# Attention, routing, experts and MLP in one kernel: the attention calls of three engines written out in another order

### Which function is being tuned?

```python
def _attn_ref(q, k, v, a_re, a_im):          # B, H, S, D = 2, 8, 768, 48
    mag = np.sqrt(a_re * a_re + a_im * a_im)
    scale = np.minimum(mag, 0.999) / (mag + 1e-06)
    a_re_n, a_im_n = (a_re * scale, a_im * scale)
    for t in range(S):
        ar, ai = (a_re_n[:, :, t, :, None], a_im_n[:, :, t, :, None])
        new_re = ar * S_re - ai * S_im
        new_im = ar * S_im + ai * S_re
        kv = np.einsum('bhd,bhe->bhde', k[:, :, t], v[:, :, t])
        S_re, S_im = (new_re + kv, new_im)
        y[:, :, t] = np.einsum('bhd,bhde->bhe', q[:, :, t], S_re)
...
def _moe_ref(x, w_gate, w1, w2, capacity):   # N, D, E, F = 1536, 384, 8, 1024
    logits = x @ w_gate
    expert_idx = np.argmax(logits, axis=1)
...
    h = np.maximum(np.einsum('ecd,edf->ecf', disp, w1), 0.0)
    y = np.einsum('ecf,efd->ecd', h, w2)
...
def _moe2_ref(x, w_in, w_out, alpha):        # d_ff = 2048
    h = x @ w_in
    g = np.maximum(h, 0.0) + alpha * np.minimum(h, 0.0)
    return g @ w_out
```

### Which lines change?

The loops over steps are replaced by straight lists of calls on ScalarE, VectorE and TensorE. The calls do the same work. At the beginning block 0 goes through logarithms, inverses, correction, angle and sines by itself, with its sines ahead of block 1's exponentials; the third part's logarithms, inverses, correction and angle (frame 1's) come ahead of the first query copies on ScalarE; frame 2's logarithms to angle lie among the groups of frame 0 and the first of frame 1; and the row transposes and logits begin in frame 1. The state update of a group becomes a function of its own (`add_group`) and is placed apart from `apply_group`. Waits are added where an order was implied before. The order of frame 0 on each engine, and parts of the rest:

```diff
@@ -479,6 +477,7 @@
                 A(qT[:, g % 4, :], TRQ[0:DP, :], ACT.Copy).then_inc(q_out, 1)
 
             def k_evacuate(f, g):
+                act.wait_ge(transposed, 8 * f + (g + 1))
                 act.wait_ge(scored, KT_FREE + 8 * f + (g + 1 - 2))
                 A(kT[:, g % 2, :], TRK[0:DP, :], ACT.Copy).then_inc(k_out, 1)
 
...
@@ -493,54 +492,100 @@
 
 
             table(LOGS)
-            for n in range(2):
-                square(n)
-            for n in range(2):
-                logs(n)
-            for n in range(2):
-                inverses(n)
-            for n in range(2):
-                correction(n)
-            for n in range(2):
-                angle(n)
+            square(0)
+            logs(0)
+            square(1)
+            inverses(0)
             squares(2)
+            correction(0)
+            angle(0)
+            logs(1)
+            inverses(1)
             exps(0, 0)
+            correction(1)
+            sin_cos(0, 0)
+            angle(1)
+            logs(2)
+            inverses(2)
             exps(0, 1)
-            sin_cos(0, 0)
+            correction(2)
+            angle(2)
             sin_cos(0, 1)
-            for step in range(8 * NF + 3):
-                f, s = step // 8, step % 8
-                if f < NF and step >= 2:
-                    q_evacuate(f, s)
-                    if f >= 1:
-                        k_evacuate(f, s)
-                if step >= 4 and step % 2 == 0 and (s != 2 or f == 0):
-                    y_evacuate((step - 4) // 8, (step - 4) % 8 // 2)
-                if f >= 1 and s == 1:
-                    y_evacuate(f - 1, 3)
-                n = f + 2
-                if f + 1 < NF:
-                    if s == 0:
-                        logs(n)
-                    if s == 1:
-                        inverses(n)
-                    if s == 2:
-                        correction(n)
-                    if s == 3:
-                        angle(n)
-                        table(EXPS)
-                    if s == 4:
-                        exps(f + 1, 0)
-                        exps(f + 1, 1)
-                        table(TRIG)
-                    if s == 5 and n + 1 < PARTS:
-                        squares(n + 1)
-                    if s == 6:
-                        sin_cos(f + 1, 0)
-                    if s == 7:
-                        sin_cos(f + 1, 1)
-                for t in LOGITS_AT.get(step - 8 * (NF - 1), ()):
-                    xT_evacuate(t)
+            q_evacuate(0, 2)
+            exps(1, 0)
+            squares(3)
+            q_evacuate(0, 3)
+            exps(1, 1)
+            q_evacuate(0, 4)
+            y_evacuate(0, 0)
+            logs(3)
+            q_evacuate(0, 5)
+            sin_cos(1, 0)
+            q_evacuate(0, 6)
+            y_evacuate(0, 1)
+            q_evacuate(0, 7)
+            inverses(3)
+            q_evacuate(1, 0)
+            k_evacuate(1, 0)
+            correction(3)
+            y_evacuate(0, 2)
+            q_evacuate(1, 1)
+            k_evacuate(1, 1)
+            sin_cos(1, 1)
+            k_evacuate(1, 2)
+            q_evacuate(1, 2)
+            angle(3)
+            y_evacuate(0, 3)
+            k_evacuate(1, 3)
+            q_evacuate(1, 3)
+            exps(2, 0)
+            q_evacuate(1, 4)
+            k_evacuate(1, 4)
+            y_evacuate(1, 0)
...
+            y_evacuate(1, 1)
+            q_evacuate(1, 7)
+            k_evacuate(1, 7)
+            xT_evacuate(0)
+            q_evacuate(2, 0)
+            k_evacuate(2, 0)
+            y_evacuate(1, 2)
+            xT_evacuate(1)
+            q_evacuate(2, 1)
+            k_evacuate(2, 1)
+            xT_evacuate(2)
+            q_evacuate(2, 2)
+            k_evacuate(2, 2)
+            y_evacuate(1, 3)
+            sin_cos(2, 1)
+            k_evacuate(2, 3)
+            xT_evacuate(3)
...
+            xT_evacuate(11)
             table(EXPS)
             act.wait_ge(less_max, 1)
...
@@ -621,10 +666,11 @@
             dve.sem_inc(g_all, G_FREE)
             dve.wait_ge(consts, 1)
 
-            def squared_abs(n):
-
+            def re_square(n):
                 dve.wait_ge(a_dma[n], 32)
                 TT(part(t1, n), part(aa, n), part(aa, n), ALU.mult).then_inc(re_squared, 1)
+
+            def abs_square(n):
                 dve.wait_ge(im_squared, n + 1)
                 dve.wait_ge(re_squared, n + 1)
                 TT(part(t1, n), part(t1, n), part(lr, n), ALU.add).then_inc(u_ready, 1)
...
-            for n in range(2):
-                squared_abs(n)
-            for n in range(2):
-                tangent(n)
-            for n in range(2):
-                clip_log(part(lr, n), n)
-            for n in range(2):
-                correct_log(part(lr, n), part(t1, n), n)
+            re_square(0)
+            abs_square(0)
+            re_square(1)
+            tangent(0)
+            clip_log(0)
+            correct_log(0)
+            abs_square(1)
+            phase(0, 0)
+            tangent(1)
+            scale(0, 0)
             squared_sum(2)
-            phase(0, 0)
-            scale(0, 0)
+            rotate(0, 0)
+            clip_log(1)
+            rotate(0, 1)
+            correct_log(1)
+            rotate(0, 2)
+            first_q_evacuate(0)
+            rotate(0, 3)
             phase(0, 1)
+            k_evacuate(0, 0)
+            clip_log(2)
+            tangent(2)
+            first_q_evacuate(1)
+            k_evacuate(0, 1)
+            state(0, 0)
+            correct_log(2)
+            k_evacuate(0, 2)
             scale(0, 1)
-
-            rotate(0, 0)
-            rotate(0, 1)
-            k_evacuate(0, 0)
-            first_q_evacuate(0)
-            rotate(0, 2)
-            k_evacuate(0, 1)
-            first_q_evacuate(1)
             mask_scores(0, 0)
-            for f in range(NF - 1):
-                attend(f, f + 1)
-            attend(NF - 1, None)
+            carry_angle(1, 0)
+            rotate(0, 4)
+            mask_scores(0, 1)
+            rotate(0, 5)
+            k_evacuate(0, 3)
+            scale(1, 0)
+            mask_scores(0, 2)
+            rotate(0, 6)
+            squared_sum(3)
...
@@ -950,6 +1036,7 @@
 
             def Th_sums(f, j):
                 if first_frame(f):
+                    pe.wait_ge(turn_consts, 1)
                     pe.wait_ge(theta_ready, parts(f, j))
                 else:
                     pe.wait_ge(carried, 2 * f + j - 1)
@@ -970,6 +1057,8 @@
                 x.then_inc(transposed, 1)
 
             def score_group(f, g):
+                if (f, g) == (0, 0):
+                    pe.wait_ge(exp_ready, 2)
                 pe.wait_ge(q_out, Q_FREE + 8 * f + (g + 1))
                 pe.wait_ge(k_out, K_FREE + 8 * f + (g + 1))
                 pe.wait_ge(masked, SC_FREE + 8 * f + (g + 1 - 2))
@@ -978,41 +1067,48 @@
                     x = MM(SC[g % 2][:, c], lhsT=kT[:, g % 2, c], rhs=qT[:, g % 4, c], start=True, stop=True)
                 x.then_inc(scored, 1)
 
-            def apply_group(f, g, more):
+            def values(f, g, i):
+                return vv[:, bass.ds(f * (2 * BW) + (g // 2 * UW + (g % 2 * G4 + i) * D), D)]
+
+            def values_here(f, g):
+                if g == 0:
+                    pe.wait_ge(qkv_here, f + 1)
+                    if f == 0:
+                        pe.wait_ge(phi_ready, 2)
+
+            def apply_group(f, g):
                 j, b = g // 4, g // 2 % 2
+                values_here(f, g)
                 pe.wait_ge(masked, SC_FREE + 8 * f + (g + 1))
                 if g % 2 == 0:
                     pe.wait_ge(y_out, Y_FREE + 4 * f + g // 2)
-
-
                     pe.wait_ge(state_out, U_FREE + 6 * f + (b + 1 if j else -2 * (1 - b)))
                 w = w1 if j else w0
-
-                def v(i):
-                    return vv[:, bass.ds(f * (2 * BW) + (j * BW + b * UW + (g % 2 * G4 + i) * D), D)]
-
                 for i in range(G4):
                     h = g % 2 * G4 + i
                     for r in ROW_HALVES:
-                        MM(YB[r, h * D:(h + 1) * D], lhsT=sc[:, g % 2, i * P + r.start:i * P + r.stop], rhs=v(i),
-                           start=True, stop=False)
+                        MM(YB[r, h * D:(h + 1) * D], lhsT=sc[:, g % 2, i * P + r.start:i * P + r.stop],
+                           rhs=values(f, g, i), start=True, stop=False)
                     for r in ROW_HALVES:
                         x = MM(YB[r, h * D:(h + 1) * D], lhsT=qT[:, g % 4, i * P + r.start:i * P + r.stop],
                                rhs=w[:, b * UW + h * D:b * UW + (h + 1) * D], start=False, stop=True)
                 x.then_inc(applied, 1)
-                if more or j == 0:
-
-
-                    if g % 2 == 0:
-                        pe.wait_ge(state_out, U_FREE + 6 * f + (-1, 1, 2, 3)[g // 2])
-                    for i in range(G4):
-                        h = g % 2 * G4 + i
```

(343 more changed lines are left out.)

3 lines of the change are left out of this document (removed).

### What does the profiler show before the change?

One profiled execution on the slowest core, in us unless ns is written; L12 is line 12 of the kernel. 1 busy time (PEld: TensorE's weight loads), 2 busy tenths in 40 slices (PEclk: granted clock), 3 DMA queues, 4 the chain that ended last, 5 costly groups with the idle time before them and its releaser, 6 DMA issues.

```text
span 534.0 us, 9866 instructions
## 1 busy us (share of the span) xinstructions
PE 456.1 (85%) x3712; PEld 412.5 (77%) x3712; DVE 348.6 (65%) x551; ACT 270.4 (51%) x425; POOL 43.9 (8%) x50
## 2 busy tenths in 40 slices
PE   0538887889981079999999998999999999999995
PEld 0327677689871079999999997988989999899985
DVE  2589596595317057777767776777747877487751
ACT  5997769863433056666665663333333333334312
POOL 2000000000015850000000000000021000110002
PEclk9968998999995569999999999999999999999999
DMA  8980010010002497666676664333324332230001
GB/s 315 421 328 2 3 4 1 2 4 3 2 2 89 150 329 229 191 197 189 190 218 207 201 197 117 110 99 108 90 87 144 95 118 89 80 98 1 0 1 61
DMA packets 27149, 63.75 MB, mean 119 GB/s; under 512 B 7894, under 2 KB 9430, under 8 KB 27100
## 3 DMA queue, kind: packets, MB, share of 16 engines
q1 hardware_dynamic: 25564, 58.34, 34.2%
q0 software_dynamic: 1536, 4.74, 2.3%
HBM read 58.28 MB, written 4.76 MB: 118 GB/s over the span
## 4 chain that ended last, share of the span: by engine, by line
PE 74%; DVE 6%; DMA 5%; ACT 4%; issue 4%; POOL 3%; SPq 2%; DVEq 0%; POOLq 0%; ACTq 0%
PE banks L1116 16%; PE banks L1118 16%; PE banks L1117 16%; PE banks L1126 8%; DMA vv<-v_rows 4%; PE banks L1127 4%; PE banks L978 3%; POOL rows_by_slot L391 3%; PE banks L936 2%; PE banks L966 2%; PE banks L997 2%; PE banks L969 2%; PE banks L1000 1%; PE banks L1110 1%; PE banks L1020 1%
## 5 line engine op out<-in xcount | busy, mean ns | idle before, releaser
L856 DVE TENSOR_TENSOR w_lo<-raw_early,w_hi 128x768 fp32r<-128x768 f32 x84 | 80.0, 956 | 30.5 <-ACT w_hi L552 29.5
L597 ACT ACTIVATE g_hi<-g_all 128x512 fp32r<-128x512 f32 x48 | 30.4, 632 | 118.8 <-DVE g_all L909 118.8
L552 ACT ACTIVATE w_hi<-raw_early 128x768 fp32r<-128x768 f32 x84 | 70.3, 843 | 32.2 <-PE banks L1127 32.0
L1116 PE MATMUL banks<-w_hi,g_hi 128*128 128x384 f32 x192 | 65.1, 339 | 0.5 <-DVE g_lo L911 0.5
L1118 PE MATMUL banks<-w_hi,g_lo 128*128 128x384 f32 x192 | 65.0, 339 | 0.0
L1117 PE MATMUL banks<-w_lo,g_hi 128*128 128x384 f32 x192 | 64.9, 338 | 0.0
L1126 PE MATMUL banks<-h_hi_lo,w_hi 128*128 128x448 f32 x192 | 63.9, 378 | 0.7 <-DVE h_hi_lo L872 0.7
L911 DVE TENSOR_TENSOR g_lo<-g_all,g_hi 128x512 fp32r<-128x512 f32 x48 | 33.2, 693 | 44.3 <-ACT g_hi L597 44.3
L1116 PE MATMUL banks<-ys_hi,w_hi 128*128 128x512 f32 x144 | 56.1, 390 | 1.4 <-DVE ys_lo L886 1.4
L1118 PE MATMUL banks<-ys_hi,w_lo 128*128 128x512 f32 x144 | 57.1, 397 | 0.0
L1117 PE MATMUL banks<-ys_lo,w_hi 128*128 128x512 f32 x144 | 56.8, 394 | 0.0
(11 more groups left out here) (146 smaller groups left out, 941.5 us busy)
## 6 DMA issues: line engine op xcount, KB each, us to landing
raw_early<-weights SPq DMA_DIRECT2D x84, 384.0 KB, 3.6
raw_late<-weights SPq DMA_DIRECT2D x28, 384.0 KB, 3.1
xq<-q_rows SPq DMA_DIRECT2D x3, 776.0 KB, 17.0
xq<-rows_by_slot SPq DMA_DIRECT2D x12, 194.0 KB, 4.1
kk<-k_rows SPq DMA_DIRECT2D x3, 768.0 KB, 18.1
vv<-v_rows SPq DMA_DIRECT2D x3, 768.0 KB, 19.5
aa<-a_re_rows SPq DMA_DIRECT2D x2, 768.0 KB, 11.0
th<-a_im_rows SPq DMA_DIRECT2D x2, 768.0 KB, 12.3
```

Of the source, the lines that this page charges most:

```text
L552: A(wh[:, slot, :], raw[slot], ACT.Copy).then_inc(w_hi, 1)
L597: A(gh[:, c % GBUF, :], gg[:, c % GBUF, :], ACT.Copy).then_inc(g_hi, 1)
L856: TT(wl[:, slot, :], raw[slot], wh[:, slot, :].bitcast(F32), ALU.subtract).then_inc(w_lo, 1)
L1116: MM(o, lhsT=whi, rhs=mhi, start=first, stop=False)
```

### What were the times without the change?

| what | value |
| --- | --- |
| time, median of 3 | 535.58 us (534.78 to 536.91) |
| profiled execution | 535.94 us |
| its span | 534.0 us |
| TensorE matmul busy | 456.1 us (85%) |
| VectorE busy | 348.6 us (65%) |
| ScalarE busy | 270.4 us (51%) |
| GpSimd busy | 43.9 us (8%) |
| chain that ended last | TensorE 74%, VectorE 6%, DMA 5%, ScalarE 4%, issue 4%, GpSimd 3% |

### Did it help?

The kernel now needs 2.3% less time.

The changed kernel takes 523.12 us (median of 4, 522.26 to 523.59) against 535.29 us in the same rounds: ratio 0.9769, 95% interval 0.9749 to 0.9789, 12.2 us less. The last logits of attention end at 147.6 us instead of 159.8 us, also 12.2 us. Routing, experts and MLP, which the change does not touch, take 372.9 us behind that in the profiled execution, against 374.2 us before; in the later runs, all with the same calls there, this part takes 373.1 to 374.5 us, so 1.3 us between two executions says nothing.

The account below looks back on a forecast made before the run. TensorE was taken as the bound: 106 us left from 43 us gives 149 us, with 5% waits attention ends near 154 instead of 160 us, so 535.6 - 6 = 529.5 us, range 523.5 to 537.

Parts of the forecast that it names:

- 106 us of TensorE work are left at 43 us: Attention: of TensorE's 109.9 us busy between 33 and 160 us, about 4 us fit before 43 us, leaving 106 us.
- 5% of waits: Rest of attention after 43 us: TensorE waits add 5%, moving its end from 149 us without waits to near 154 us.
- A first frame 3 to 6 us late: Start of attention: ScalarE's longer list of calls makes the first frame start 3 to 6 us late.
- The third query copy: ScalarE's copy of the third query group, begun at 42.44 us before, would come at about 48 us.
- The angle of frame 2: ScalarE's angle call for the third frame would end near 85 us instead of 95.6 us.
- The other side: Fixed queue order keeps the beginning's 3 to 6 us delay, total about 539 us; chance of slower 0.15.
- Early routing: Row transposes and logits move into frame 1, as part of making TensorE the bound; no size of its own.

### Why was the prediction too careful?

Forecast was 529.5 us, 6 us less; measured were 523.1 us, 12.2 us less. The direction and the mechanism (TensorE, left idle by the old order, becomes the bound) held, the size did not, and the time fell just below the range. A moment below is counted from the start of the span; groups, blocks and frames are those of the description of the kernel.

- **Main cause, shown.** The old order left TensorE idle in the first two frames, and the new one fills it: from 49 to 96 us it is busy 46.25 us instead of 37.81 us, and from 60 to 90 us it has no gap. With the old order's calls up to the angle of frame 1 and the new order behind them the kernel took 524.8 us; with the new order up to the end of frame 0 and the old behind it, 528.6 us; with all but the routing calls in the new order, 529.9 us; with the new functions and all calls in the old order, 534.8 us. With 5 us more TensorE work in groups 3 to 8 of the 24 groups of heads, the new order became 3.9 us slower: TensorE is the bound there. The old order became 1.4 us slower by the same, but the added work also kept its granted clock up, so that this run says little about its gaps. Which single moves in the order of frame 0 earn the gain is open.
- **The term that was mis-sized: "106 us of TensorE work are left at 43 us".** The forecast took TensorE's 109.9 us of busy time between 33 and 160 us in the old order, less about 4 us done before 43 us. Measured are 100.2 us, busy time from 43 us on in the changed kernel. The error of 5.7 us is nearly the whole miss of 6.4 us and has two parts. 3.8 us: from 33 to 43 us TensorE is busy 7.8 us and not 4. Block 1's sums and the first two state updates, which need no masked scores, come there, and the first scores start at 40.7 us where about 43 was forecast. The old order was already busy 7.15 us in this stretch, so 4 us was too low by its own trace. 1.9 us: 109.9 us of busy time was read as fixed work, but in the new order it is 108.0 us. The same calls of the whole of attention took 117.8 us of busy time before (7.9 us of them ahead of 33 us) and 114.5 us after (6.5 us). Part of the old time had been run at the lower clock: the mean granted clock was 0.57 from 33 to 43 us and 0.93 from 49 to 96 us in the old order, and 0.91 and 1.00 in the new.
- **5% of waits: right.** Between 43 us and the end of attention, 147.6 us, TensorE is idle 104.6 - 100.2 = 4.4 us, 4.4% of its work.
- **A first frame 3 to 6 us late, from ScalarE's list: right as a time, wrong as a cost.** The third query copy was put at 48 us and came at 47.0, the first finished rows were copied 4.3 us late. But with the new beginning alone and the old order behind it the kernel is only 1.9 us slower (536.8 us), and in the whole the late start costs nothing that can be seen, because TensorE did other work meanwhile. The angle of frame 2 was expected to end near 85 us and ended at 82.8 us.
- **The other side, a late start that isn't made up (539 us):** it did not come true for the change, but it does where a call stands before the sums that it needs. With block 0's sines put behind block 1's exponentials, ScalarE stood 4.07 us and the kernel took 527.2 us; with VectorE's correction late as well, 7.85 us and 532.6 us.
- **Early routing was named and not priced.** The forecast counted it only as part of the full TensorE. Putting the row transposes and logits back into frame 2 costs 7.5 us (529.9 us). 5.3 us of that are in attention, where TensorE and ScalarE then pass one tile to and fro and TensorE is idle 3.9 us of the 28 us from 120 us on, instead of 0.8 us.
- **The clock was left out.** With filler products that keep the granted clock at 1.00 in the old order's gaps, that order takes 532.6 us, 2.3 us less. So about 2.3 us of the gain are the clock, a by-product of closing the gaps.

### What carries over to other kernels?

When a reordering makes one engine the bound, sum its remaining work at one clock from a stretch without gaps, and ask what of it can run before the late start and not only how late the start is. Spread small jobs that hand one buffer to and fro between two engines (here the routing tiles) over a stage where both have other work; put together into the last frame they cost 7.5 us. Before work is moved to an idle engine, look at what the busy neighbour's calls take beside it. When work is added to a kernel to find its bound, look at the granted clock too: the added work can raise it and so hide its own cost.

### What did the runs show of the hardware?

- GpSimd's 128x1536 float32 product takes 2.75 to 3.46 us (VectorE 1.75 us). Beside it single VectorE calls went from 0.96 to 2.55 us and from 0.55 to 3.10 us, and in another run from 0.95 to 3.50 us. They ended 0.4 to 0.8 us behind the end of the GpSimd call beside them, about what each takes alone; spans on GpSimd are rough.
- A float32 product of 128 columns took 0.23 us as a filler (25 in 5.82 us) and a transpose of 128 columns 0.11 us, both at the full clock; sized by the transpose, the fillers were twice too long.
- The release of frame 0's q, k and v waited for the sync engine's queue, not for the data: the six weight loads ahead of it in that queue took 8.69 us to issue, until 26.1 us. With the wait for the data and the release put ahead of the weight loads, the queue was past that wait by 17.7 us. It made no difference here, because ScalarE and VectorE came later.
